# Token blocks of 512 and 480 instead of 512 and 448 in an attention and two-MLP kernel

**Trace summary.** The page is one execution under the profiler, slowest core; times in us unless marked ns, Lnnn a source line. Parts: engine busy times, 40 slices in busy tenths (PEclk is TensorE's granted clock), DMA queues, the critical chain, the costliest instruction groups (busy, mean ns, idle before and its releaser), DMA issues.

```text
span 2169.8 us, 27815 instructions
## 1 busy us (share of the span) xinstructions
PE 2156.1 (99%) x9653; PEld 1813.8 (84%) x9653; DVE 1413.1 (65%) x2143; ACT 1301.1 (60%) x2202; POOL 318.3 (15%) x471
## 2 busy tenths in 40 slices
PE   9999999999999999999999999999999999999999
PEld 7788888888988888888898888888898888888888
DVE  5676666666766666665656777777786666666654
ACT  4666666666665564555557666666676555455554
POOL 0441121211570000000044000000067000000000
PEclk9899999999999999999999999999999999999999
DMA  8101211111220010100111001001022001010000
GB/s 298 56 10 59 78 37 61 49 66 40 73 66 11 30 39 1 40 11 27 63 40 52 30 10 39 27 14 37 29 69 66 14 26 40 1 40 25 13 20 17
DMA packets 57819, 93.53 MB, mean 43 GB/s; under 512 B 4432, under 2 KB 32336, under 8 KB 57680
## 3 DMA queue, kind: packets, MB, share of 16 engines
q1 hardware_dynamic: 57680, 91.77, 12.7%
HBM read 67.11 MB, written 24.64 MB: 42 GB/s over the span
## 4 chain that ended last, share of the span: by engine, by line
PE 99%; ACT 0%; DVE 0%; DMA 0%; issue 0%; SPq 0%; DVEq 0%
PE ring L361 52%; PE acc L361 41%; PE acc L542 2%; PE ring L542 2%; PE ring L607 1%; PE acc L566 0%; PE acc L607 0%; DMA qk_raw<-k 0%; ACT out_sb L980 0%; PE ring L575 0%; DVE work L1211 0%; SPq L372 0%; ACT work L918 0%; PE acc L590 0%; ACT s_sb L795 0%
## 5 line engine op out<-in xcount | busy, mean ns | idle before, releaser
L361 PE MATMUL ring<-xp,w 128*128 128x512 f32 (+1 forms) x5040 | 1271.1, 387 | 0.5 <-DVE work L1211 0.2
L361 PEld LDWEIGHTS ring<-xp,w 128*128 128x128 f32 x5040 | 945.6, 188 | 179.6 <-DVE work L1211 1.2
L361 PE MATMUL acc<-gp,wo 128*128 128x512 f32 (+1 forms) x4032 | 1032.5, 386 | 1.1 <-DVE gp L1257 0.4
L361 PEld LDWEIGHTS acc<-gp,wo 128*128 128x128 f32 x4032 | 755.9, 188 | 146.3 <-DVE gp L1257 2.2
L1211 DVE TENSOR_TENSOR work<-ring,work 128x512 f32<-128x512 f32 (+1 forms) x240 | 163.3, 680 | 247.3 <-PE ring L361 245.4
L958 ACT ACTIVATE gp<-work 128x512 fp32r<-128x512 f32 (+1 forms) x144 | 89.7, 623 | 317.8 <-DVE work L1237 317.8
L1203 DVE TENSOR_TENSOR ring<-ring,work 128x512 f32<-128x512 f32 (+1 forms) x240 | 165.0, 688 | 164.2 <-PE ring L361 162.2
L1257 DVE TENSOR_TENSOR gp<-work,gp 128x512 fp32r<-128x512 f32 (+1 forms) x240 | 168.8, 703 | 101.2 <-ACT gp L958 91.9
L1262 DVE TENSOR_TENSOR gp<-work,gp 128x512 fp32r<-128x512 f32 (+1 forms) x240 | 164.9, 687 | 102.7 <-ACT gp L966 102.7
L889 ACT ACTIVATE work<-ring 128x512 f32<-128x512 f32 (+1 forms) x240 | 141.1, 588 | 106.9 <-PE ring L361 106.8
L883 ACT ACTIVATE ring<-ring 128x512 f32<-128x512 f32 (+1 forms) x240 | 137.5, 573 | 17.4 <-PE ring L361 1.1
(11 more groups left out here) (104 smaller groups left out, 1600.2 us busy)
## 6 DMA issues: line engine op xcount, KB each, us to landing
raw<-v_t SPq DMA_DIRECT2D x20, 512.0 KB, 5.3
x_kept<-out_sb SPq DMA_DIRECT2D x20, 512.0 KB, 3.0
raw<-x_kept SPq DMA_DIRECT2D x20, 512.0 KB, 5.0
out_t<-out_sb SPq DMA_DIRECT2D x20, 512.0 KB, 3.0
wo_raw<-w_out SPq DMA_DIRECT2D x28, 256.0 KB, 3.0
qk_raw<-q SPq DMA_DIRECT2D x24, 256.0 KB, 2.7
qk_raw<-k SPq DMA_DIRECT2D x24, 256.0 KB, 2.9
qk_raw<-q SPq DMA_DIRECT2D x15, 384.0 KB, 3.5
```

Source lines behind the costliest of these rows:

```text
L361: ins = nc.tensor.matmul(out, w[c][a], x[c][d], start=first and n == 0, stop=last and n == len(terms) - 1, skip_group_check=True)
```

**Timings so far.**

| what | value |
|---|---|
| time, median of 3 runs | 2168.16 us (2164.99 to 2168.76) |
| the profiled execution's own time | 2171.66 us |
| its span | 2169.8 us |
| mean granted TensorE clock | 0.996 of full speed |
| TensorE matmul busy (PE) | 2156.1 us, 99% of the span |
| TensorE weight load busy (PEld) | 1813.8 us, 84% |
| VectorE busy (DVE) | 1413.1 us, 65% |
| ScalarE busy (ACT) | 1301.1 us, 60% |
| GpSimd busy (POOL) | 318.3 us, 15% |
| the chain that ended last | PE 99%; ACT, DVE, DMA, issue 0% each |

**Computes.**

```python
qn = q / (np.linalg.norm(q, axis=1, keepdims=True) + 1e-06)
kn = k / (np.linalg.norm(k, axis=1, keepdims=True) + 1e-06)
a = softmax(kn.transpose(0, 2, 1) @ qn / tau)      # 256 x 256 for each batch
x = (v @ a).reshape(12032, 256)
h = x @ w_in
x = (h - np.tanh(h)) @ w_out                       # phase A
gate = 1.0 / (1.0 + np.exp(-(x @ w_gate)))
out = (gate * (x @ w_val)) @ w2_out                # phase B
```

**Change tried.** Before, pairs 0 to 4 have blocks of 512 tokens and pair 5 has blocks of 448. After, pairs 0 to 3 have blocks of 512 and pairs 4 and 5 have blocks of 480. The number of pairs, quads and matmuls is the same, and so is the sum of the tokens.

```diff
-    LAST = (SEQ - 2 * N * (PAIRS - 1)) // 2
+    WIDTHS = (N,) * 4 + (480,) * 2
...
     def width(i):
 
-        return LAST if i == PAIRS - 1 else N
+        return WIDTHS[i]
...
         def token0(block):
             b, n = divmod(block, PER_BATCH)
-            return b * SEQ + n // 2 * 2 * N + n % 2 * width(n // 2)
+            return b * SEQ + 2 * sum(WIDTHS[:n // 2]) + n % 2 * width(n // 2)
```

More of the change, by code:

```diff
@@ L42, in attention_moe_kernel @@
     QUADS = {"A": FH // 2, "B": FP}
-    assert CK == 2 and 0 < LAST <= N and 2 * (N * (PAIRS - 1) + LAST) == SEQ and LAST % 32 == 0
+    assert CK == 2 and len(WIDTHS) == PAIRS and 2 * sum(WIDTHS) == SEQ and max(WIDTHS) == N
     assert T == G * (GROUPS - 1) + 2 == G1 * (GROUPS1 - 1) + 1
```

**After the run.** The kernel needs nearly the same time, 0.19% more.

The changed kernel took 2171.9 us (median of 22 runs, 2169.25 to 2175.35) against 2168.07 us before (22 runs, 2164.99 to 2170.82). The ratio is 1.0019, with a 95% interval of 1.0013 to 1.0025: slower by about 3.8 us.

What follows compares the result with a forecast made beforehand. The prediction took TensorE's stream of matmuls to bound the kernel: 4.0 us gained on 480-column matmuls, 0.3 us lost in the tail, 3.7 us less in sum, about 2164.4 us. It forecast 2164.3 us, between 2161.2 and 2168.3.

Steps and rivals of the forecast that it cites:

- TensorE's stream of matmuls sets the time: Whole kernel: TensorE holds 99% of the chain and is busy without a gap in the stretches that the change touches.
- no wait would be new: Phase A: new waits called unlikely, as VectorE is busy 72% of a 512-column stretch.
- the price of a 480-column matmul: The 3,024 new matmuls: 213.3 ns each against a mean of 214.7, 1.33 ns less, 4.0 us gained.
- a floor set by weight loads: 448-column matmuls: loads, busy 187 ns for each matmul, hold them at 202.7 ns, 2.7 ns above the line through 512.
- the prediction's line: Matmul cost by columns: a column per cycle, 26.7 ns for 64 columns, drawn through 512 at 226.7 ns.
- The 216 ns of the scores' matmuls: Scores: 216 ns at only 256 columns, cited as showing a floor too.
- The straight line through both points: Matmul cost taken as straight between 448 and 512 columns, so that nothing changes; within 0.2% had chance 0.56.
- The strongest way to the other side: 1,512 matmuls growing from 448 columns cost 24 ns more each, nothing comes back: 36 us, 2204 us; slower had chance 0.06.
- The tail: End of the kernel: some eight operations of 0.6 to 0.9 us, each about 7% longer on 480 columns, add 0.3 us.

**Why the prediction was wrong.**

**What bounds the kernel.** That TensorE's stream of matmuls sets the time, and that no wait would be new, was right: PE is 99% of the chain before and after, its two long waits lie in the first 65 us in both, and from the first pair's matmuls to the end the stream took 2041.8 us against 2037.9 and 2038.3 in two traces of before.

**The step that failed** was the price of a 480-column matmul, the mean time from its start to the next one's. The prediction took 448 to sit 2.7 ns above a line through 512 with a column per cycle, on a floor set by weight loads, and so put 480 at 213.3 ns and the gain at 4.0 us. Measured, 480 takes 216.7 ns in all four stretches (phases A and B of both batches) of the changed kernel. Two of them cost 433.3 ns where one of 512 and one of 448 cost 226.7 + 202.7 = 429.3: 4.0 ns lost for each such couple in place of 2.7 gained. That is the main cause of the slowdown. In three of the four stretches there are 396 + 360 + 396 couples, 4.6 us; in the first phase 448 had run at 206.7 ns mostly, which leaves nothing to lose; and a few quads of weight work had 206.7 ns in the other stretches too, which brings the sum nearer to the 3.8 us measured. The traces bear this out pair by pair: from start to start, pairs 4 and 5 together took 0.0, 1.2, 0.9 and 1.8 us longer in the four stretches than in the trace of before whose page is shown, 3.8 us in all (the last figure holds the tail's 0.4), and the other pairs 0.3 us less.

That it is the width, and not where the narrowed pairs stand, was shown with the same columns cut in two ways: 480 in all pairs took 2112.5 us, and 512 and 448 in turn 2097.4. Against the kernel before, run beside each, 14.0 us lie between them; the measured prices say up to 18 us (4.0 ns for each of 4,536 couples), and the prediction's line said 12 us the other way.

The Trainium skill (TensorE: Matmul & The Clock Gate, Back-to-back issue gap) gives N / 2.4 + 2.5 ns for the gap of an isolated matmul. Here the excess over N / 2.4 is 13.3 to 16.7 ns in most stretches (20.0 where 448 columns ran at 206.7 ns) and does not grow or fall evenly with N, so the measurement decides.

**The floor** does not exist at 448 columns. With six widths in one kernel 432 columns took 195.8 ns, under the 202.7 that the prediction took for a floor. And with loads of 64 columns in place of 128, busy 135 ns in place of 188, a matmul of 512, 480 and 448 columns took 230.0, 220.0 and 202.2 ns, none of them freed of its excess. Whether loads bind at fewer than 432 columns no run tried. The 216 ns of the scores' matmuls at 256 columns was no support: their operands are plain float32, and nothing showed that they share a limit with the split ones.

The Trainium skill (TensorE: Matmul & The Clock Gate, LDWEIGHTS) has a load take its columns over 1.2 GHz. The 53 ns between 64 and 128 columns (188 - 135) agree with that slope, and the whole load, 188 ns, is longer than the 107 ns that is the estimate from it for 128 columns.

**The error of method** was to lay a slope of one column per cycle through one measured point and call the other point the exception. Two widths show neither slope nor bend. The straight line through both points, which the prediction named as the likelier way for nothing to change, gave 214.7 ns and was nearer; the truth lay 2.0 ns above it. The prediction gave its best chance, 0.56, to a change within 0.2%, and the measured 0.19% falls there; but it went the other way, so this was luck and no merit of the mechanism. Nor do the last steps of its sum agree to the tenth: 2168.16 less 3.7 is 2164.5, and no row gives the 0.2 us down to the 2164.3 forecast.

**The strongest way to the other side**, 480 as slow as 512 and 36 us lost, had the right direction and some nine times the size: narrowing from 512 to 480 gives back 10.0 ns, not 0 and not 13.3.

**The tail** was forecast at 0.3 us and grew by 0.4, from 6.87 to 7.24 us between the first VectorE operation after the last quad and the end of the last ScalarE one.

What sets the excess over a column per cycle, and why it is 13.3 ns at 512 and 16.7 at 480, stays open. A weight load shorter by 53 ns did not remove it; no run tried another layout of the operands in memory or another order of the split products.

**What to carry to other kernels.**

Where one engine's stream is the whole time, price a new shape by a run at that very shape; two measured widths don't give the third to 2 ns, and 3,024 matmuls turn 2 ns into 6 us. Recutting a fixed number of columns into as many pieces gains or loses only by how far the cost is from straight, so look for such a bend first, with several widths in one kernel that leaves work out. When the difference is a few microseconds, compare traces from a common point behind the start: here the start alone differed by 3.2 us between two executions of one kernel.

**What the runs showed of the hardware.**

Matmuls of a steady stream don't step evenly. These are times from start to start, in ns, of ten matmuls in a row, read from the traces (480 in after, 448 in the first trace of before at two places, 496 in the kernel with six widths):

```
480, phase B, first batch:    221 213 220 213 221 213 220 212 221 213
448, phase B, second batch:   202 200 206 203 202 203 199 207 202 203
448, phase A, first batch:    207 207 206 207 207 206 207 207 206 207
496, phase A, second batch:   220 220 220 220 220 220 220 220 220 220
```

480 swings between two steps about a mean of 216.7, 448 goes through five steps or stays at one slower step, and 496 stays at 220.0 or goes over to 223.3 and keeps that. It looks as if the stream fell into step with something of a fixed beat, but no run shows with what. The lasting cadences, the mean times from one matmul's start to the next, fit a common step: 206.7, 210.0, 216.7, 220.0, 223.3, 226.7 and (with loads of 64 columns) 230.0 ns are 62, 63, 65, 66, 67, 68 and 69 times 3.33 ns, which is eight columns at a column per cycle, while 202.7 ns is 304 such steps over five matmuls and 195.8 ns 235 over four. So between 512 and 480 columns, 32 columns apart, the time fell by three steps where a column per cycle would give four. This is worked out from the windows of these runs alone. A cadence can last through a whole pair, and what picks it is not plain: in the kernel with six widths 448 followed 464 in all four phases, and ran at 202.7 ns in three of them and at 206.7 in the last. The windows view of the first trace of before shows the slower cadence of 448 in its first phase, four quads in 37.20 us, 206.7 ns each:

```profile
559.24:596.44 37.20, 37.20 (x182) 33.60 (x181) 30.96 (x46) 27.29 (x51) 28.39 (x40) 1.00 0.21 58
```

The start was a second surprise. The windows view of the stretch from 40 to 60 us has a granted clock of 0.78 in the first trace of before and 0.83 in after:

```profile
40.00:60.00 20.00, 20.00 (x98) 18.19 (x96) 6.84 (x15) 7.79 (x10) 0.00 (x0) 0.78 0.85 296
```

```profile
40.00:60.00 20.00, 17.18 (x92) 15.16 (x90) 8.82 (x21) 9.18 (x16) 1.41 (x2) 0.83 0.76 261
```

In a second trace of before, another execution of the same kernel, it is 0.70:

```profile
40.00:60.00 20.00, 17.33 (x83) 15.38 (x81) 8.20 (x20) 8.54 (x15) 1.41 (x2) 0.70 0.70 243
```

In all three the clock falls in this stretch, in which the one-column matmuls of the norms stand (from 52 to 57 us, in the midst of them, it was 0.50 in the first trace of before, the 1.2 GHz level), and how much of the stretch that takes differs between executions of kernels that do the same there. That alone doesn't explain the starts: the second trace of before had the lowest clock here and still came to the same nine matmuls of the first pair 3.2 us earlier than the first, at 128.24 us against 131.46; what else differed is not shown.
